# Attention tiles written out, queries decayed as they leave the transpose, state copies on ScalarE, five load buffers

## The chip, the cores and the metric

One core of a Trainium2 chip runs the whole program. The metric is the device time of one execution in microseconds (us), as the median of several runs.

## The reference

Three stages follow each other. The change touches the first.

```python
# stage 1: decayed linear attention, B=8, H=8, S=576, D=64
scores = scale * np.matmul(q, k.transpose(0, 1, 3, 2))
Dmat = np.where(rel >= 0, gamma[:, None, None] ** rel[None, :, :], 0.0)   # rel = i - j, gamma per head
x = np.matmul(scores * Dmat, v)            # -> 4608 tokens x 512
# stage 2: one of 8 experts per token, the largest of x @ w_gate + modality_bias
out[mask] = gate_w * (relu(x[mask] @ w1[e]) @ w2[e])
# stage 3
h = relu(x @ w_in);  out = (h * h) @ w_out
```

## The kernel before

**Tiles.** Stage 1 cuts the 4608 tokens into 36 tiles of 128. A batch row has 576 tokens, that is four and a half tiles, so nine tiles make a pair of rows. Tile 4 of each nine (the seam) holds the end of one row and the beginning of the next. There are four passes of nine tiles. The first is written out, the other three are a hardware loop on each engine (`pairs`). Tile t of pass g is number n = t - 9g.

**One tile.** gamma^(i-j) is split in two: q is multiplied by scale * gamma^i (table `decay_sb[:, n, 0]`), k by gamma^-j (`decay_sb[:, n, 1]`). Inside a tile the causal mask is then the only thing left, and all earlier tiles of the row come in through a running state k^T v. The steps, with their engines:

- SyncE loads k, q and v of a tile into one of three buffers `qkv` (L341). Before it reuses a buffer it waits until the outputs of the tile in it are done (`o_done`). A seam tile takes six transfers, two for each of k, q, v. In passes 1 and 2 a piece of the first expert's weights is loaded behind each of the first eight tiles (L354).
- GpSimd (POOL) multiplies k by its decay into `k_s` (L508), and scatters the finished rows of tile t-3 with an indirect transfer (`scatter`, L497).
- VectorE multiplies q by its decay into `q_s` (`scale_q`, L733), two tiles ahead.
- TensorE transposes `q_s` and `k_s` of the next tile into the banks `ps_qt` and `ps_kt` (L1089). ScalarE copies them out (L576, L577).
- TensorE makes the scores; VectorE masks them in two halves (L836). `add_state` adds k^T v to the state bank. `outputs` multiplies the masked scores by v and, except for the first tile of a pass, adds the eight products with the state.
- ScalarE copies the output bank into `xt_a` (L594). VectorE copies the state bank in two halves into `state_sb` (L858).
- Routing of the tile before: TensorE transposes `xt_a` back (L1111) and multiplies it by the gate weights (`gate_logits`). VectorE's `route_a` finds the expert (logits, top, neg_max, first, chosen, onehot, L790 to L802), ScalarE takes the exponential (`softmax_sum`, L611). TensorE ranks the tokens (`ranks`), VectorE's `route_b` turns that into places (L811 to L827). `gate_logits` writes the bank that `route_b` reads, and waits until its third operation, `base` (L814), is done.
- In the last two passes ScalarE and VectorE split a weight piece per tile (L598, L872).

**What sets the order.** Each engine runs its instructions in the order in which they are written below; semaphores join the engines. Nothing is reordered. All `mm` calls have the line of the helper, L1076.

Of the kernel before, what the change touches and what calls it, by code (L numbers as in the profile page):

```python
# [36 lines left out]
RING = 3  # L37

# [4 lines left out]


def pairs(eng, body):

    body(0, True)
    with eng.Fori(1, PAIRS) as g:
        body(g, False)
# [27 lines left out]


def next_pair(eng, g, do):

    if isinstance(g, int):
        do(g + 1)
    else:
        with eng.If(g < PAIRS - 1):
            do((g + 1).with_bounds(min_val=2, max_val=PAIRS - 1))


def first_weights(eng, g, n, do):


    if not isinstance(g, int) and n < KF:
        with eng.If(g > PAIRS - 3):
            last = g.with_bounds(min_val=PAIRS - 2, max_val=PAIRS - 1)
            do(last, (last - (PAIRS - 2)) * KF + n)
# [17 lines left out]
def routed_network(nc, q, k, v, modality, w_gate, mod_bias, w1, w2, w_in, w_out, decay, out):  # L112
# [26 lines left out]
    with ExitStack() as ctx:  # L139
# [67 lines left out]

        qkv = [at(f"qkv{r}", 6 * r, [P, 3, DIM]) for r in range(RING)]
        q_s = [at(f"q_s{r}", 18 + 2 * r, [P, DIM]) for r in range(RING)]
        k_s = [at(f"k_s{r}", 24 + 2 * r, [P, DIM]) for r in range(RING)]  # L210
        q_t = [at(f"q_t{r}", 42 + 2 * r, [P, HP, P]) for r in range(RING)]
        k_t = [at(f"k_t{r}", 48 + 2 * r, [P, HP, P]) for r in range(RING)]
        scores_sb = at("scores_sb", 54, [P, 2, HP, P])
        state_sb = at("state_sb", 58, [P, HP, P])
        wg_sb = at("wg_sb", 60, [P, KD, P])
        xt_a = at("xt_a", 62, [P, KD, P])
        x_row = [at(f"x_row{r}", 128 + 2.25 * r, [P, ROW]) for r in range(RING)]
# [12 lines left out]
        x_in = at("x_in", 135, [P, 2, ROW])  # L230
        xt_h = at("xt_h", 41, [P, KD, P], F32R)
        xt_l = at("xt_l", 43, [P, KD, P], F32R)
        hid = at("hid", 45, [P, FF])
        hidt_h = at("hidt_h", 49, [P, KF, P], F32R)
        hidt_l = at("hidt_l", 53, [P, KF, P], F32R)
        y_sb = at("y_sb", 57, [P, 2, DIM])
# [32 lines left out]
        q_loaded, k_loaded, v_loaded = ([sem(f"{a}_loaded{r}") for r in range(RING)] for a in "qkv")  # L269
        q_scaled, k_scaled = sem("q_scaled"), sem("k_scaled")  # L270
        qk_transposed, q_t_ready, k_t_ready = sem("qk_transposed"), sem("q_t_ready"), sem("k_t_ready")
# [9 lines left out]
        seam_begun = sem("seam_begun")  # L281
# [35 lines left out]
        DMAS = [2 if n == SEAM else 1 for n in range(PAIR)]  # L317
        DMAS_PAIR = [sum(DMAS[r::RING]) for r in range(RING)]
# [3 lines left out]
        def loaded(g, n):  # L322

            return 16 * (DMAS_PAIR[n % RING] * g + sum(DMAS[n % RING:n + 1:RING]))

# [4 lines left out]
        def _(sp):  # L330
            def load_pair(g, first):
                for n in range(PAIR):
                    r = n % RING
                    if not (first and n < RING):

                        sp.wait_ge(o_done, PAIR * g + n - RING + 1)
                    parts = ([(0, SEAM * P, EDGE, 0), (1, 0, P - EDGE, EDGE)] if n == SEAM
                             else [(0, n * P, P, 0)] if n < SEAM else [(1, n * P - SEQ, P, 0)])
                    for a, src, arrived in ((1, k_v, k_loaded), (0, q_v, q_loaded), (2, v_v, v_loaded)):
                        for b, s0, rows, p0 in parts:  # L340
                            sp.dma_start(qkv[r][p0:p0 + rows, a, :].rearrange("p (h d) -> p h d", h=HEADS),  # L341
                                         src[2 * g + b, s0:s0 + rows]).then_inc(arrived[r], 16)
                    if not first and n < KF:

                        with sp.If(g < 2):
                            load_piece(w1_raw[:, n // 2, n % 2 * 512:(n % 2 + 1) * 512],
                                       w1_v[first_expert, :, n // 2, n % 2 * 512:(n % 2 + 1) * 512])
                        with sp.If(g == 2):
                            if n == 0:
                                sp.wait_ge(first_loaded, 16 * KF)  # L350
                            load_piece(w2_raw[:, n, :], w2_v[first_expert, :, n, :])
# [4 lines left out]
            load_pair(0, True)  # L356
            sp.wait_ge(first_known, 3)
            first_expert = sp.value_load(first_i[0:1, 0:1], min_val=0, max_val=EXPERTS - 1)
            with sp.Fori(1, PAIRS) as g:
                load_pair(g, False)  # L360
# [116 lines left out]
        def _(pool):  # L477
# [13 lines left out]
            def scatter(t, n):  # L491

                r = n % RING
# [6 lines left out]
            def scale_pair(g, first):  # L500
                for n in range(PAIR):
# [16 lines left out]
            for t in range(TILES - 3, TILES):  # L518
                scatter(t, t % RING)
# [857 lines left out]
```

## Time and profile before

| | |
|---|---|
| time, median of 3 runs | 1546.24 us (1544.14 to 1548.19) |
| the profiled execution | 1552.6 us, span 1551.0 us |
| TensorE busy | 97% of the span |
| VectorE, ScalarE, POOL busy | 40%, 28%, 8% |
| mean granted TensorE clock | 0.992 |

Busy shares are means over three stages. The attention stage ends near 280 us of the span, and its numbers are read from views of that stretch. A busy TensorE is not one at its peak, since matmuls are pipelined and their ends are modelled. The core, the program and the inputs are the same in all runs.

### The profile page before, as it was taken

To read this page: it belongs to the slowest core of one execution; us is meant where nothing else is said; L and a number is where in the kernel's file an instruction comes from. 1 tells how busy PE (TensorE), PEld (TensorE's weight loads), DVE (VectorE), ACT (ScalarE), POOL (GpSimd) and SP (SyncE) were. 2 spreads that over 40 slices of the span, in tenths; PEclk is the share of its full clock that TensorE was granted. 3 is DMA by queue.
4 is the path that set the end of the run, shared out by engine and by line. 5 is a ranking of instruction groups with operands and counts; after the bars stand their busy time and mean duration, and the time that the engine had idled before them with its cause. 6 is when DMAs were issued, how large, how long until landed. Compare 5 with 4: busy or idle time off the path is not lost.

```text
span 1551.0 us, 26022 instructions
## 1 busy us (share of the span) xinstructions
PE 1502.0 (97%) x8533; PEld 1254.5 (81%) x8534; DVE 627.4 (40%) x1363; ACT 426.8 (28%) x772; POOL 125.8 (8%) x134
## 2 busy tenths in 40 slices
PE   7998889899999999999999999999999999999999
PEld 6887778688888888887788888888888888888887
DVE  5888878452322522232443232232323223232322
ACT  3333434231211311111442232222323222232322
POOL 3333222110000000000000000000000000000000
PEclk9999999999999999999999999999999999999999
DMA  7776764651111111111321010010101001010000
GB/s 141 178 184 163 171 143 97 235 190 47 41 48 41 41 41 47 42 41 62 124 75 55 1 41 14 0 54 0 54 0 54 0 0 54 0 54 0 27 0 27
DMA packets 151286, 100.21 MB, mean 65 GB/s; under 512 B 117084, under 2 KB 125440, under 8 KB 151232
## 3 DMA queue, kind: packets, MB, share of 16 engines
q1 hardware_dynamic: 142416, 71.77, 18.0%
q0 software_dynamic: 7952, 27.68, 4.8%
q8 instruction: 23, 0.38, 0.1%
q10 hardware_dynamic: 864, 0.14, 0.1%
q14 instruction: 31, 0.25, 0.1%
HBM read 68.71 MB, written 30.85 MB: 64 GB/s over the span
## 4 chain that ended last, share of the span: by engine, by line
PE 85%; DMA 5%; DVE 4%; issue 3%; SPq 1%; ACT 0%; DVEq 0%; ACTq 0%; POOLq 0%
PE bank L1076 80%; DMA qkv<-in_q 4%; PE bank L1244 2%; PE bank L1215 1%; DVE first L797 1%; PE bank L1293 1%; DVE scores_sb L836 1%; SPq L341 1%; PE bank L1089 1%; DVE state_sb L858 0%; PE bank L1111 0%; DMA y_in<-y_rows 0%; DMA x_sorted<-x_row,place_i 0%; DVE top L793 0%; DVE onehot L802 0%
## 5 line engine op out<-in xcount | busy, mean ns | idle before, releaser
L1076 PE MATMUL bank<-x2t_h,w2nd 128*128 128x512 f32 x1152 | 378.3, 391 | 0.9 <-DVE x2t_l L1037 0.9
L1076 PE MATMUL bank<-w2nd,sq_h 128*128 128x512 f32 x1152 | 357.1, 391 | 0.0
L1044 DVE TENSOR_TENSOR sq<-relu 128x512 f32<-128x512 f32 x144 | 99.7, 692 | 521.0 <-ACT relu L695 520.9
L1076 PEld LDWEIGHTS bank<-x2t_h,w2nd 128*128 128x128 f32 x1152 | 217.4, 189 | 46.5 <-issue 1.2
L1076 PEld LDWEIGHTS bank<-w2nd,sq_h 128*128 128x128 f32 x1152 | 214.5, 188 | 46.1 <-issue 2.5
L695 ACT ACTIVATE relu<-bank 128x512 f32<-128x512 f32 x144 | 86.2, 598 | 553.5 <-PE bank L1076 553.5
L1076 PE MATMUL bank<-x2t_l,w2nd 128*128 128x512 f32 x576 | 224.9, 390 | 0.0
L1076 PE MATMUL bank<-w2nd,sq_l 128*128 128x512 f32 x576 | 224.4, 390 | 0.0
L1076 PEld LDWEIGHTS bank<-x2t_l,w2nd 128*128 128x128 f32 x576 | 108.6, 189 | 22.6
L1076 PEld LDWEIGHTS bank<-w2nd,sq_l 128*128 128x128 f32 x576 | 108.0, 188 | 22.6
L1076 PE MATMUL bank<-w_h,xt_h 128*128 128x512 f32 x296 | 119.4, 403 | 2.5 <-DVE xt_l L885 2.5
L1076 PE MATMUL bank<-w_h,hidt_h 128*128 128x512 f32 x296 | 119.0, 402 | 1.9 <-DVE hidt_l L982 1.9
L1076 PE MATMUL bank<-w_h,xt_l 128*128 128x512 f32 x296 | 116.4, 393 | 0.0
L1076 PE MATMUL bank<-w_h,hidt_l 128*128 128x512 f32 x296 | 116.0, 392 | 0.0
L1076 PE MATMUL bank<-w_l,xt_h 128*128 128x512 f32 x296 | 115.8, 391 | 0.0
L1076 PE MATMUL bank<-w_l,hidt_h 128*128 128x512 f32 x296 | 115.2, 389 | 0.0
L1049 DVE TENSOR_TENSOR sq_l<-sq,sq_h 128x512 fp32r<-128x512 f32 x144 | 99.8, 693 | 13.0
L702 ACT ACTIVATE sq_h<-relu 128x512 fp32r<-128x512 f32 x144 | 91.2, 633 | 4.6
L635 ACT ACTIVATE hidt_h<-bank 128x512 fp32r<-128x512 f32 x74 | 40.2, 595 | 180.6 <-PE bank L1244 175.7
L1006 DVE TENSOR_SCALAR y_sb<-bank,meta 128x512 f32<-128x512 f32 x37 | 27.8, 751 | 147.3 <-issue 133.2
L890 DVE TENSOR_SCALAR hid<-bank 128x512 f32<-128x512 f32 x37 | 25.6, 691 | 126.1 <-PE bank L1076 126.0
L549 POOL DMA_INDIRECT y_rows<-y_sb,meta x37 | 37.3, 1008 | 402.8 <-DVE y_sb L1006 402.8
(153 smaller groups left out, 1689.0 us busy)
## 6 DMA issues: line engine op xcount, KB each, us to landing
x_in<-x_sorted SPq DMA_DIRECT2D x37, 260.0 KB, 2.7
y_in<-y_rows SPq DMA_DIRECT2D x36, 256.0 KB, 3.7
out<-out_sb SPq DMA_DIRECT2D x36, 256.0 KB, 2.1
qkv<-in_k SPq DMA_DIRECT2D x32, 256.0 KB, 3.3
qkv<-in_q SPq DMA_DIRECT2D x32, 256.0 KB, 4.1
qkv<-in_v SPq DMA_DIRECT2D x32, 256.0 KB, 4.4
w_raw<-in_moe_w POOLq DMA_DIRECT2D x4, 2048.0 KB, 10.9
w_raw<-in_moe_w SPq DMA_DIRECT2D x16, 256.0 KB
```

Source lines behind the costliest of these rows:

```text
L341: sp.dma_start(qkv[r][p0:p0 + rows, a, :].rearrange("p (h d) -> p h d", h=HEADS), src[2 * g + b, s0:s0 + rows]).then_inc(arrived[r], 16)
L549: pool.indirect_dma_start(y_rows, bass.IndirectOffsetOnAxis(ap=meta[:, u, 0:1].bitcast(I32), axis=0), y_sb[:, u, :], None).then_inc(y_stor ...
L635: act.activation(hidt_h[:, 4 * j:4 * j + 4, :].rearrange("p k i -> p (k i)"), PT[j][:], ACT.Copy)\
L695: act.activation(relu2[:, c % 2, :], PH2[c % 2][:], ACT.Relu).then_inc(relu2_ready, 1)
L702: act.activation(sq_h[:, c % 2, :], relu2[:, c % 2, :], ACT.Square).then_inc(sq_h_ready, 1)
L797: dve.scalar_tensor_tensor(out=first8[:], in0=logits[:], scalar=top[:, 0:1], in1=down8[:], op0=ALU.is_equal, op1=ALU.mult).then_inc(route_ ...
L890: dve.tensor_scalar(hid[:, 512:1024], PH[1][:], 0.0, None, ALU.max).then_inc(hid_ready[1], 1)
L1006: dve.tensor_scalar(y_sb[:, u, :], PY[:], meta[:, u, 1:2], None, ALU.mult).then_inc(y_ready, 1)
L1044: dve.tensor_tensor(sq[:, c % 2, :], relu2[:, c % 2, :], relu2[:, c % 2, :], ALU.mult).then_inc(sq_ready, 1)
L1049: dve.tensor_tensor(sq_l[:, c % 2, :], sq[:, c % 2, :], sq_h[:, c % 2, :], ALU.subtract).then_inc(sq_l_ready, 1)
L1076: return nc.tensor.matmul(*args, skip_group_check=True, **kw)
L1244: ins = nc.tensor.transpose(PT[j][:, m * P:(m + 1) * P], hid[:, c * P:(c + 1) * P], ident[:])
```

## The change

- The loops are gone: all 36 tiles are written out on every engine.
- q is no longer scaled before the transpose. TensorE transposes it straight from `qkv`, and VectorE multiplies the transposed bank by `decay_t` on the way out (`queries_t`), one tile ahead, between the masks and `route_b`. A seam tile takes two such multiplies, since its table columns lie apart.
- `decay_t` is a transposed table of 576 columns. It is made once at the start: ScalarE spreads the decay of five tiles over the heads' columns (`spread_decay`), TensorE transposes each (`transpose_decay`), VectorE copies them (`decay_columns`). Three are made ahead of tile 0, two behind its scores and masks.
- The state copies move from VectorE to ScalarE (`next_state`), behind `xt_a`. `softmax_sum` moves behind them.
- q and k have a transpose semaphore each. `q_t` and `k_t` have two buffers instead of three.
- There are five load buffers instead of three. A load waits for the outputs of the tile five before.
- Several tensors lie at other addresses.

```diff
-            def load_pair(g, first):
-                for n in range(PAIR):
-                    r = n % RING
-                    if not (first and n < RING):
-
-                        sp.wait_ge(o_done, PAIR * g + n - RING + 1)
+            def load_tile(t):
+                r, g, n = t % IN_RING, t // PAIR, t % PAIR
+                if t >= IN_RING:
+
+                    sp.wait_ge(o_done, t - IN_RING + 1)
...
+            def spread_decay(n):
+                act.activation(spread[:, n, :].rearrange("p (h d) -> p h d", h=HEADS),
+                               decay_sb[:, n, 0, :].unsqueeze(2).broadcast_to([P, HEADS, HD]), ACT.Copy)\
+                   .then_inc(decay_spread, 1)
...
+            def next_state(t):
+
+                act.wait_ge(state_done, states(t) // 2 + 1)
+                act.wait_ge(o_done, t + 1)
+                for w in range(2):
+                    half = slice(w * HD, (w + 1) * HD)
+                    act.activation(state_sb[half, :, half],
+                                   ps_state[half, 0:HP * HD].rearrange("p (m d) -> p m d", m=HP), ACT.Copy)\
+                       .then_inc(state_ready, 1)
+
+            act.wait_ge(decay_loaded, 16)
+            for n in range(SPREADS):
+                spread_decay(n)
+            keys_t(0)
+            act.wait_ge(zeroed, ZEROED)
+            for t in range(TILES):
+                if t > 0:
+                    x_rows(t - 1)
+                if t + 1 < TILES:
+                    keys_t(t + 1)
+                i = t % PAIR + (t // PAIR - (PAIRS - 2)) * KF
+                if t // PAIR >= PAIRS - 2 and t % PAIR < KF:
+                    first_piece_high(i)
+                x_columns(t)
+                if t % PAIR < PAIR - 1:
+                    next_state(t)
+                if t > 0:
+                    softmax_sum(t - 1)
...
+            def queries_t(t):
+                dve.wait_ge(q_transposed, t + 1)
+                pos = t * P % SEQ
+                parts = [(0, EDGE), (EDGE, P)] if is_seam(t) else [(0, P)]
+                for i0, i1 in parts:
+                    at0 = (pos + i0) % SEQ
+                    dve.tensor_tensor(q_t[t % T_RING][:, :, i0:i1],
+                                      ps_qt[:].rearrange("p (m i) -> p m i", m=HP)[:, :, i0:i1],
+                                      decay_t[:, :, at0:at0 + i1 - i0], ALU.mult).then_inc(q_t_ready, 1)
...
+            for t in range(TILES):
+                mask_scores(t)
+                if t == 0:
+                    decay_columns(3)
+                    decay_columns(4)
+                    dve.wait_ge(decay_t_ready, SPREADS)
+                if t + 1 < TILES:
+                    queries_t(t + 1)
+                if t >= 2:
+                    route_b(t - 2)
+                if t == 1:
+                    set_bias()
+                if t // PAIR >= PAIRS - 2 and t % PAIR < KF:
+                    first_piece_low(t % PAIR + (t // PAIR - (PAIRS - 2)) * KF)
+                if t > 0:
+                    route_a(t - 1)
...
+            def transpose_q(t):
+                pe.wait_ge(q_loaded[t % IN_RING], loaded(t))
+                if t > 0:
+                    pe.wait_ge(q_t_ready, q_t_parts(t - 1))
+                for m in range(HP):
+                    ins = nc.tensor.transpose(ps_qt[:, m * P:(m + 1) * P], qkv[t % IN_RING][:, 0, m * P:(m + 1) * P], ident[:])
+                ins.then_inc(q_transposed, 1)
...
+            transpose_decay(0)
+            transpose_decay(1)
+            transpose_decay(2)
+            transpose_q(0)
+            transpose_k(0)
+            for t in range(TILES):
+                scores(t)
+                if t == 0:
+                    transpose_decay(3)
+                    transpose_decay(4)
```

How the instructions stand on VectorE from the end of `route_a` in tile 2 to the place in tile 3 where q is scaled, before:

```order
L802 TENSOR_SCALAR onehot<-down,chosen 128x8
L858 COPY state_sb<-bank 64x4x64 x2
L836 TENSOR_TENSOR scores_sb<-bank,causal 128x512 x2
L811 TENSOR_TENSOR place<-bank,base 128x8
L813 TENSOR_TENSOR place8m<-place,onehot 128x8
L814 TENSOR_TENSOR base<-base,bank 128x8
L816 TENSOR_REDUCE place_f<-place8m 128x1
L821 CAST place_i<-place_f 128x1
L822 COPY x_row_68<-token_i 128x1
L825 TENSOR_SCALAR total<-sum_all 128x1
L827 RECIPROCAL x_row_68<-total 128x1
L733 TENSOR_TENSOR q_s_53<-qkv_50,decay_sb 128x512
```

The same stretch now, up to `base`:

```order
L808 TENSOR_SCALAR onehot<-down,chosen 128x8
L838 TENSOR_TENSOR scores_sb<-bank,causal 128x512 x2
L731 TENSOR_TENSOR q_t_57<-bank,decay_t 128x4x64 x2
L816 TENSOR_TENSOR place<-bank,base 128x8
L818 TENSOR_TENSOR place8m<-place,onehot 128x8
L819 TENSOR_TENSOR base<-base,bank 128x8
```

The state copies are gone from ahead of the masks, and the multiply of q (here for tile 4, a seam tile, so in two parts) stands ahead of `place` and `base` instead of behind `route_b`.

On ScalarE, from one copy of the output bank (`xt_a`) to the next, before:

```order
L594 ACTIVATE xt_a<-bank 128x512
L605 ACTIVATE x_row_69<-bank 128x512
L576 ACTIVATE q_t_58<-bank 128x512
L577 ACTIVATE k_t_61<-bank 128x512
L611 ACTIVATE probs_e,sum_all<-logits,neg_max 128x8
L594 ACTIVATE xt_a<-bank 128x512
```

The same stretch now:

```order
L584 ACTIVATE xt_a<-bank 128x512
L592 ACTIVATE state_sb<-bank 64x4x64 x2
L579 ACTIVATE probs_e,sum_all<-logits,neg_max 128x8
L573 ACTIVATE x_row_66<-bank 128x512
L562 ACTIVATE k_t_60<-bank 128x512
L584 ACTIVATE xt_a<-bank 128x512
```

The copy of q is gone, two half-height state copies stand behind `xt_a`, and the exponential (`probs_e`) stands behind them instead of right ahead of the next `xt_a`.

## Rows read from the trace of the kernel before

**Rows 1.** Chain that ended last, 60 to 163 us: start us, us, what.

```profile
100.57 0.37 SPq L341
101.03 3.98 DMA qkv<-in_q
...
114.16 0.37 SPq L341
```

**Rows 2.** Timeline, ScalarE, 0 to 280 us: start us, us, instruction, idle before it.

```profile
16.89 0.60 ACT L594 ACTIVATE xt_a<-bank 128x512 f32<-128x512 f32 x1 [1.37 <-PE bank L1076]
...
64.94 0.60 ACT L594 ACTIVATE xt_a<-bank 128x512 f32<-128x512 f32 x1 [0.88 <-PE bank L1076]
...
271.67 0.60 ACT L594 ACTIVATE xt_a<-bank 128x512 f32<-128x512 f32 x1 [0.79 <-PE bank L1076]
```

**Rows 3.** Waits, 0 to 280 us: who waited for whom, us, times, longest.

```profile
DVE q_s L733 <- DMA qkv<-in_q: 23.5, 26, 5.2
...
PE bank L1076 <- DVE base L814: 17.7, 21, 4.1
...
PE bank L1111 <- ACT xt_a L594: 9.2, 7, 2.1
...
DVE scores_sb L836 <- issue: 8.3, 2, 4.5
```

**Rows 4.** Windows: stretch, its length, each engine's busy time, PEclk, DMA share, GB/s.

```profile
100.00:135.00 35.00, 33.08 (x390) 29.15 (x390) 31.02 (x96) 13.94 (x31) 11.83 (x11) 1.00 0.78 187
...
143.00:146.40 3.40, 3.40 (x33) 3.02 (x32) 3.26 (x8) 0.99 (x3) 2.42 (x2) 0.55 0.24 80
```

**Rows 5.** Timeline of one ordinary tile, 113.9 to 120.7 us.

```profile
113.92 1.16 PE L1076 MATMUL bank<-q_t,k_t 64*128 64x128 f32 x16
...
114.83 0.88 DVE L858 COPY state_sb<-bank 64x256 f32<-64x256 f32 x2
...
115.74 1.29 DVE L836 TENSOR_TENSOR scores_sb<-bank,causal 128x512 f32<-128x512 f32 x2
...
116.58 0.69 PE L1076 MATMUL bank<-qkv,k_s 128*64 128x64 f32 x16
...
116.94 0.15 DVE L811 TENSOR_TENSOR place<-bank,base 128x8 f32<-128x8 f32 x1
...
117.43 1.16 PE L1076 MATMUL bank<-wg_sb,xt_a 128*128 128x128 f32 x8 [0.16 <-DVE base L814]
...
118.57 0.69 DVE L733 TENSOR_TENSOR q_s<-qkv,decay_sb 128x512 f32<-128x512 f32 x1 [0.38 <-DMA qkv<-in_q]
...
119.00 1.14 POOL L497 DMA_INDIRECT x_sorted<-x_row,place_i  x1 [4.60 <-DVE x_row L827]
...
119.64 1.62 DVE L797 SCALAR_TENSOR_TENSOR first<-logits,top,down 128x8 f32<-128x8 f32 x1
...
120.17 1.05 POOL L508 TENSOR_TENSOR k_s<-qkv,decay_sb 128x512 f32<-128x512 f32 x1
...
120.63 1.16 PE L1076 MATMUL bank<-q_t,k_t 64*128 64x128 f32 x16
```

**Rows 6.** Three lines by themselves: duration ns min/median/max, first and last start.

```profile
L836 DVE TENSOR_TENSOR scores_sb<-bank,causal x64: 680/686/693, 12.6 to 267.3; 128x512 f32<-128x512 f32 x64
...
L733 DVE TENSOR_TENSOR q_s<-qkv,decay_sb x36: 684/693/2187, 6.4 to 256.6; 128x512 f32<-128x512 f32 x36
...
L497 POOL DMA_INDIRECT x_sorted<-x_row,place_i x36: 967/1132/1467, 28.4 to 278.4; - x36
```

**Rows 7.** Timeline of the start, 10 to 13 us.

```profile
10.42 2.08 PE L1076 MATMUL bank<-q_t,k_t 64*128 64x128 f32 x16 [1.27 <-ACT k_t L577]
...
12.43 1.12 PE L1089 MATMUL bank<-ident,q_s 128*128 128x128 f32 x4
12.63 1.29 DVE L836 TENSOR_TENSOR scores_sb<-bank,causal 128x512 f32<-128x512 f32 x2 [1.23 <-PE bank L1076]
...
13.34 1.06 PE L1089 MATMUL bank<-ident,k_s 128*128 128x128 f32 x4
```

More of the change, by code:

```diff
@@ L76, in expert_tiles @@
             last_tiles(i)
[L79 to L94, printed above, removed]
 def groups(eng, group):
@@ L205, in at @@
             return nc.alloc_sbuf_tensor_at(name, shape, dt, offset=start + int(kib * 1024))
[L208 to L217, printed above, removed]
+        qkv = [at(f"qkv{r}", 6 * r, [P, 3, DIM]) for r in range(IN_RING)]
+        k_s = [at(f"k_s{r}", 30 + 2 * r, [P, DIM]) for r in range(RING)]
+        q_t = [at(f"q_t{r}", 36 + 2 * r, [P, HP, P]) for r in range(T_RING)]
+        k_t = [at(f"k_t{r}", 40 + 2 * r, [P, HP, P]) for r in range(T_RING)]
+        scores_sb = at("scores_sb", 44, [P, 2, HP, P])
+        state_sb = at("state_sb", 48, [P, HP, P])
+        wg_sb = at("wg_sb", 50, [P, KD, P])
+        xt_a = at("xt_a", 52, [P, KD, P])
+        x_row = [at(f"x_row{r}", 128 + 2.0625 * r, [P, ROW]) for r in range(RING)]
+        decay_t = at("decay_t", 134.1875, [P, HP, SEQ])
+        spread = at("spread", 144, [P, SPREADS, DIM])
         pad_rows = at("pad_rows", 176, [P, EXPERTS, ROW])
@@ L762, in _ @@
             dve.tensor_copy(base[:], region[:]).then_inc(s_dve0, 1)
+            for n in range(3):
+                decay_columns(n)
+            dve.wait_ge(decay_t_ready, 3)
+            queries_t(0)
             dve.wait_ge(s_setup_dma, 48)
@@ L786, in route_a @@
                 dve.wait_ge(logits_done, t + 1)
-                if not (isinstance(t, int) and t == 0):
+                if t > 0:
                     dve.wait_ge(exp_done, t)
@@ L1107, in transpose_x @@
                 pe.wait_ge(xt_ready, t + 1)
-                if not (isinstance(t, int) and t == 0):
+                if t == 0:
+                    pe.wait_ge(decay_t_ready, SPREADS)
+                else:
                     pe.wait_ge(x_ready, t)
@@ L1114, in ranks @@
             def ranks(t):
-                if isinstance(t, int) and t == 0:
+                if t == 0:
                     pe.wait_ge(s_dve0, SETUP)
@@ L1123, in gate_logits @@
                 pe.wait_ge(xt_ready, t + 1)
[L1124 removed]
+                if t == 0:
                     pe.wait_ge(s_setup_dma, 48)
@@ L1146, in add_state, with outputs @@
                         head = slice(m * P + w * HD, m * P + (w + 1) * HD)
-                        ins = mm(ps_state[half, m * HD:(m + 1) * HD], k_s[r][rows, head], qkv[r][rows, 2, head],
+                        ins = mm(ps_state[half, m * HD:(m + 1) * HD], k_s[t % RING][rows, head], qkv[r][rows, 2, head],
                                  start=(n in (0, SEAM) and m == 0), stop=True)
                 ins.then_inc(state_done, 1)
-            def outputs(g, n, t):
-                r = n % RING
+            def outputs(t):
+                r, n = t % IN_RING, t % PAIR
                 pe.wait_ge(scores_masked, 2 * t + 2)
-                pe.wait_ge(v_loaded[r], loaded(g, n))
-                if not (isinstance(t, int) and t == 0):
+                pe.wait_ge(v_loaded[r], loaded(t))
+                if t > 0:
                     pe.wait_ge(xt_ready, t)
@@ L1197, in _ @@
-            pairs(pe, pair_body)
+            transpose_decay(0)
[3 more added lines that the diff above has]
+            transpose_k(0)
+            for t in range(TILES):
+                scores(t)
+                if t == 0:
+                    transpose_decay(3)
+                    transpose_decay(4)
+                if t == 1:
+                    pe.wait_ge(mod_ready, 1)
+                    nc.tensor.transpose(ps_route[:, 3 * P:3 * P + TILES], mod_rows[:], ident[0:TILES, 0:TILES])\
+                      .then_inc(mod_transposed, 1)
+                if t > 0:
+                    transpose_x(t - 1)
+                if t + 1 < TILES:
+                    transpose_q(t + 1)
+                    transpose_k(t + 1)
+                if t >= 2:
+                    ranks(t - 2)
+                if t % PAIR < PAIR - 1:
+                    add_state(t)
+                if t > 0:
+                    gate_logits(t - 1)
+                outputs(t)
```

322 lines of the change are left out of this document (127 added, 195 removed).

## The prediction, made before the change was run

> **What bounds the kernel now.** I read three things in this order: the chain that ended last, the start times of one eviction that every tile has, and one ordinary tile in order of time.
>
> The chain says where the first 280 us go. In the attention stage it runs round a ring that covers two tiles: the end of a tile's outputs lets SyncE issue the load of the tile three ahead; the q part lands 3.98 us after its issue; VectorE scales it, then runs the routing step that was queued behind it, and two tiles later the next pass starts [rows 1]. It starts at 100.57 and again at 114.16, so 13.59 us for two tiles. A reader should see that the transfer is inside the ring: with three buffers a load can't be asked for before a slot is free.
>
> The eviction of the output bank (xt_a) starts at 16.89 for the first tile and at 271.67 for the last [rows 2]. That is 254.78 us for 35 tiles, 7.28 each. Tiles 0 to 7, in the written-out first pass, take (64.94 - 16.89) / 7 = 6.86 each. So the stage has an ordinary pace near 6.8 and something irregular on top.
>
> The waits name the irregular part [rows 3]: VectorE stood 23.5 us before q_s for loads, and 8.3 us in two stalls at the mask ahead of which no producer is named (one is at the turn from pass 1 to 2, the other from 2 to 3). TensorE stood 17.7 us for `base` and 9.2 us for xt_a. After such stalls the granted clock fell: 0.55 on average from 143.0 to 146.4, against 1.00 from 100 to 135 [rows 4]; the first is mostly the lower of the two levels (1.2 and 2.4 GHz), the second the upper. Such stretches come back later in the stage.
>
> The ordinary tile [rows 5], with S the start of its scores (113.92), next S at 120.63: a pace of 6.71. Masks start at S+1.82, since the state copies (114.83) are queued ahead of them; place8 follows 1.20 later, and the gate product starts 0.49 after that, at S+3.51. TensorE stood idle 0.16 there. So TensorE's own work would need 6.71 - 0.16 = 6.55: it is almost full, and no change to the other engines can give more than this plus the irregular part.
>
> **The change, part by part.**
>
> *State copies off VectorE.* The masks need no longer queue behind them. They can start when the scores are done: in tile 0 they started at 12.63, 0.13 after the end of scores (10.42 + 2.08) [rows 7]. That is S + 1.16 + 0.13 = S+1.29 instead of S+1.82.
>
> *queries_t ahead of route_b.* This is new between masks and gate product. It reads one bank and one table, 128x512, as a mask multiply does. Those took 686 ns (680 to 693) [rows 6], and two of them put place8 1.20 behind, so each costs 0.60 of queue time. The gate product thus starts at S + 1.29 + 1.20 + 0.60 + 0.49 = S+3.58, 0.07 later than now. Pace: 6.71 + 0.07 = 6.78. That VectorE loses two copies per tile gives nothing by itself in the ordinary tile: the 0.53 it frees is spent on the multiply that moves into the same place. The old q_s multiply (118.57) sat later, off this path.
> The Trainium skill (VectorE: DVE Perf Modes, the section on the TRN2 errata) gives a VectorE instruction with a PSUM source 62 cycles at 0.96 GHz more than one from SBUF. By it queries_t costs an estimated 0.065 us more than q_s and the sum would be 2.3 us smaller; the trace does not show it here, where the mask from PSUM has a median of 686 ns and q_s from SBUF 693 [rows 6].
>
> *The other loop, VectorE and POOL.* After place8 come the rest of route_b, the scatter (119.00), k_s (120.17), and `first`, which starts at 119.64 and ends only with k_s. From place8 to the end of `first` is 119.64 + 1.62 - 116.94 = 4.32; chosen, onehot and the hand-over add about 0.48 before a mask can start. With 1.80 from mask to place8 this loop needs 6.60, for a scatter of 1.14. Just under 6.78. It decides in the three tiles that open a pass after the first, whose outputs lack the eight state matmuls (about 1.1): they can't go to 5.7, and I take 6.60. A seam tile has its query multiply in two halves; 0.1 for each of four.
>
> *State copies and order on ScalarE.* A 128x512 copy takes 0.60 [rows 2], and VectorE needs 0.88 for the two state copies (114.83) [rows 5]. So two on ScalarE take at most 1.2; I take 0.9. Behind xt_a they end near S+1.6, at the latest S+1.9. The next user is add_state, behind the transposes, which now starts at S+2.66 (116.58) [rows 5]. That covers 0.8 to 1.1 us; without it TensorE would wait. softmax_sum moves behind xt_a and the copies, so xt_a no longer stands behind an exponential that waits for VectorE, which is what the 9.2 us of waits for xt_a were in good part. x_rows moves back by a tenth or so, which nothing waits for. Hence nothing.
>
> *Five load buffers.* A load is issued on the end of the tile five before, and k_s, its first user, needs it three tiles later, some 20 us against a landing of 4. The 23.5 us go. What is late next is the chain above. Three loads of 256 KB per tile at the 187 GB/s moved from 100 to 135 take 4.2 us, under 6.78. SyncE's weight pieces stay behind the same tiles.
>
> *Written-out tiles.* The two stalls of 8.3 us go with the loop turns, and so should the slow stretches behind them. I take straight code at the price of tiles 0 to 7, where no such stall is.
>
> *The start.* Five spreads on ScalarE (128x512, so about 0.6 each), twelve transposes and three table copies stand before the first query multiply. The spreads wait for the decay table only, so they run while q is on its way; I take 0.4 us later for the first scores. Behind them eight more transposes: four start-to-start are 0.91 at the early pace (12.43 to 13.34) [rows 7], so 1.8, or half of that if TensorE is at full speed by then. In all 1.2, between 0.2 and 3.
>
> *Sum.* 32 x 6.78 + 3 x 6.60 + 0.4 = 237.2 for 35 tiles, against 254.8: -17.6. Start +1.2. The stages behind are untouched and move along. -16.4. The profiled execution took 1552.6 (span 1551.0), so it would take 1536.2; it lies 6.4 above the median of the runs, 1546.24, so I forecast 1546.2 - 16.4 = 1529.8, say 1530.
>
> **Rivals.**
>
> A, *TensorE becomes the bound.* If the masks start sooner than 0.13 behind the scores and the multiply is cheap, the pace is 6.55: 35 x 0.23 = 8 more, 1522. Against: the 0.60 spacing is steady in every mask.
>
> B, *the VectorE and POOL loop decides.* Scatters range from 0.97 to 1.47 [rows 6], and each 0.1 more lengthens that loop by 0.1. At 6.95 to 7.0 in most tiles the gain is 16.4 - 7 = 9: 1537 to 1540. For: its slack is 0.18. Against: 1.14 is an ordinary one, with a median of 1.132.
>
> C, *nothing much changes.* The loads could be late for bandwidth, not for buffers, or straight code could starve as the loop did. Then the irregular part stays: 1546 to 1548. Against: 4.2 of 6.78, and 6.86 in the written-out pass.
>
> D, *slower: the query multiply is held.* It stands before `base`, on which the gate product and so everything waits. q_s reached 2187 ns where a k_s of POOL ran beside it [rows 6], and `first` takes 1.62 for 8 columns [rows 5]. If queries_t were held so, 1.63 instead of 0.60 of queue time, the pace would be 7.8: 35 x 1.03 = 36 lost, 16 gained, 1566. It decides from a spacing of 0.60 + 16.4 / 35 = 1.07 on. Against: POOL works from S+5.1 to S+7.3, the multiply runs at S+2.5 to S+3.2, and the masks never went over 693.
> The Trainium skill (SBUF — State Buffer, Who interferes with whom) says that a VectorE instruction with two SBUF inputs contends with a GpSimd one that reads SBUF, and one with at most one SBUF input does not. By it q_s could be held and queries_t can't; the trace agrees, 2187 against 693.
>
> **How the numbers follow.** The forecast, 1524 to 1536: 0.60. A 0.12, B 0.14, C 0.06, D 0.08. Likeliest 1530. For 8 in 10 the range runs from A, with a little at the start gained back, to B and the near edge of C: 1519 to 1542; D and most of C are left out. The unknown costs fit inside: pace from 6.55 (-8) to 7.0 (+8), start -1 to +1.8. A measurement of this kernel can tell about 0.3% (4.6 us) from no change. Faster by more (below 1541.6) is forecast, A and B: 0.86. Within: 0.06. Slower: 0.08.
>
> **What would show it.** In the changed profile xt_a evictions lie 6.7 to 6.9 apart, with no gap over 8 at the turns of the passes (tiles 9, 18, 27) or two tiles behind a seam. No wait for loads ahead of k_s or the q transposes past the start. TensorE's longest wait is for `base`, 0.2 per tile. queries_t 0.69, no maximum over 0.75. State copies on ScalarE 0.4 to 0.5, and no wait of add_state for them. Clock 1.00 to the end of the stage. First xt_a near 18. I am wrong if add_state waits for ScalarE, if `first` ends later than the next scores, or if stalls without a named producer are back in straight code.

## The result and the profile after

The changed kernel takes 1528.69 us (median of 4 runs, 1527.39 to 1530.48), the kernel before 1545.32 beside it (4 runs, 1544.14 to 1548.19). The ratio is 0.9884, with a 95% interval of 0.986 to 0.9908. So it is faster by 1.2%, 16.6 us, where 16.4 was forecast. The profiled execution took 1527.57, with a span of 1526.0 and a mean granted clock of 0.999 (0.992 before). Two single runs far longer than the others of the same kernel, 3852.19 us of the kernel before and 2520.72 of experiment 9, are left out of the ratios below.

Engine totals of the changed kernel, from its page: busy us, share of the span, instructions.

```profile
PE 1493.1 (98%) x8553; PEld 1247.9 (82%) x8554; DVE 614.5 (40%) x1308; ACT 433.7 (28%) x805; POOL 120.8 (8%) x134
```

The totals tell little. VectorE is at 40% as before; what changed is where its instructions stand. The stage is read from its output evictions, the rows that answer to [rows 2]. Timeline of ScalarE in the changed kernel:

```profile
15.24 0.60 ACT L584 ACTIVATE xt_a<-bank 128x512 f32<-128x512 f32 x1 [0.84 <-PE bank L1071]
...
69.18 0.60 ACT L584 ACTIVATE xt_a<-bank 128x512 f32<-128x512 f32 x1 [3.61 <-PE bank L1071]
74.86 0.60 ACT L584 ACTIVATE xt_a<-bank 128x512 f32<-128x512 f32 x1 [2.53 <-PE bank L1071]
81.94 0.60 ACT L584 ACTIVATE xt_a<-bank 128x512 f32<-128x512 f32 x1 [3.94 <-PE bank L1071]
...
249.33 0.60 ACT L584 ACTIVATE xt_a<-bank 128x512 f32<-128x512 f32 x1 [3.86 <-PE bank L1071]
```

From first to last are 234.09 us for 35 tiles, 6.69 each, against 254.78. The second, third and fourth of these lines show the turn from the first pass to the second: 5.68 into tile 9, which has no state products, then 7.08. The other two turns are 5.69 and 7.30, 5.69 and 7.31. There is no gap over 8 anywhere.

An ordinary tile of the changed kernel, which answers to [rows 5]:

```profile
108.88 1.16 PE L1071 MATMUL bank<-q_t,k_t 64*128 64x128 f32 x16
...
110.09 1.29 DVE L838 TENSOR_TENSOR scores_sb<-bank,causal 128x512 f32<-128x512 f32 x2 [0.43 <-PE bank L1071]
...
111.30 0.68 DVE L731 TENSOR_TENSOR q_t<-bank,decay_t 128x512 f32<-128x512 f32 x1
...
111.90 0.15 DVE L816 TENSOR_TENSOR place<-bank,base 128x8 f32<-128x8 f32 x1
...
112.47 1.13 PE L1071 MATMUL bank<-wg_sb,xt_a 128*128 128x128 f32 x8 [0.24 <-DVE base L819]
...
113.84 1.01 POOL L485 DMA_INDIRECT x_sorted<-x_row,place_i  x1 [4.67 <-DVE logits L796]
...
114.11 1.85 DVE L803 SCALAR_TENSOR_TENSOR first<-logits,top,down 128x8 f32<-128x8 f32 x1
...
114.88 1.05 POOL L494 TENSOR_TENSOR k_s<-qkv,decay_sb 128x512 f32<-128x512 f32 x1
...
115.64 1.16 PE L1071 MATMUL bank<-q_t,k_t 64*128 64x128 f32 x16
```

S is 108.88 and the next S 115.64: a pace of 6.76. Masks start at S+1.21, the query multiply 1.21 later, `place` 0.60 behind that, the gate product at S+3.59, and TensorE stood idle 0.24 ahead of it. The irregular part is gone. Waits of the changed kernel, 0 to 265 us, against [rows 3]:

```profile
DVE scores_sb L838 <- PE bank L1071: 18.6, 31, 2.0
...
PE bank L1071 <- DVE base L819: 13.2, 35, 1.1
...
POOL k_s L494 <- DMA qkv<-in_k: 8.8, 4, 3.1
```

The only waits for a load are k_s's four, all ahead of 20 us. VectorE now waits for TensorE's scores instead of being late for them, and TensorE waits for `base` 35 times for 13.2 us, mostly 0.24 a tile: regular where before it was irregular. A window of the changed kernel, with the columns of [rows 4], shows the granted clock at 1.00, the upper level:

```profile
60.00:130.00 70.00, 65.98 (x781) 58.31 (x781) 56.93 (x177) 28.25 (x71) 23.14 (x23) 1.00 0.79 194
```

Three lines by themselves, with the columns of [rows 6]: the query multiply never went over 692 ns, a state copy takes 372 (0.77 for a pair with what lies between), and the scatter's median fell from 1132 to 1008.

```profile
L731 DVE TENSOR_TENSOR q_t<-bank,decay_t x40: 411/680/692, 9.1 to 238.7; 128x512 f32<-128x512 f32 x32, 128x256 f32<-128x256 f32 x8
...
L592 ACT ACTIVATE state_sb<-bank x64: 364/372/383, 15.7 to 244.1; 64x256 f32<-64x256 f32 x64
...
L485 POOL DMA_INDIRECT x_sorted<-x_row,place_i x36: 967/1008/1149, 26.9 to 256.0; - x36
```

The two traces differ by 25 us, the medians by 16.6. That is the first thing to settle, and experiment 1 does.

### The profile page after: what moved, and what is told of

It reads as the page before. It is cut to its first block, busy times and chain, and to the rows that moved or that the text cites. A ratio compares the mean times of both kernels' runs of the same rounds, so it can differ in the third digit from the quotient of the medians.

```text
span 1526.0 us, 24960 instructions
## 1 busy us (share of the span) xinstructions
PE 1493.1 (98%) x8553; PEld 1247.9 (82%) x8554; DVE 614.5 (40%) x1308; ACT 433.7 (28%) x805; POOL 120.8 (8%) x134
## 3 DMA queue, kind: packets, MB, share of 16 engines
q1 hardware_dynamic: 142416, 71.77, 18.1%
## 4 chain that ended last, share of the span: by engine, by line
PE 91%; DVE 6%; issue 1%; DMA 1%; SPq 1%; ACT 0%; POOL 0%; POOLq 0%; DVEq 0%; ACTq 0%
PE bank L1071 87%; DVE scores_sb L838 3%; PE bank L1253 2%; DVE q_t L731 1%; PE bank L1224 1%; PE bank L1302 1%; DVE place8m L818 0%; SPq L353 0%; DVE onehot L808 0%; PE bank L1080 0%; DVE first L803 0%; DMA y_in<-y_rows 0%; DMA y_rows<-y_sb,meta 0%; DVE place L816 0%; DVE base L819 0%
## 5 line engine op out<-in xcount | busy, mean ns | idle before, releaser
L1071 PE MATMUL bank<-w_h,xt_h 128*128 128x512 f32 x296 | 119.4, 403 | 2.5 <-DVE xt_l L880 2.5
```

The costliest lines, as they stand in the source:

```text
L1071: return nc.tensor.matmul(*args, skip_group_check=True, **kw)
```

## The experiments

All runs below are of one core. The ratio of each is against runs of the kernel before on the same chip, whose median was 1546.7 to 1547.5 in the three sets that were timed.

**1. The kernel before once more, unchanged.**

> The kernel before, unchanged, profiled once more. The first profiled execution took 1552.6 us, 6.4 above the median, and the sum was made against it. Theory: its surplus lies in the length of the irregular stalls and in half-speed stretches, which differ from run to run, so this one ends the attention stage (last xt_a) some us before 271.67 and has another number of half-speed stretches. Rival: the profile itself costs the kernel before 6 us that ordinary executions do not pay: then the last xt_a is at 271 again and the time near 1552.

It took 1546.99. Waits of this second trace of the kernel before, 0 to 280 us:

```profile
DVE q_s L733 <- DMA qkv<-in_q: 22.0, 28, 4.7
```

And its first 265 us in one window, then the first 272 us of the trace that the prediction was made from. Both windows end just behind the last xt_a and hold the same instructions, as the counts in brackets show:

```profile
0.00:265.00 265.00, 231.78 (x2697) 203.49 (x2698) 215.79 (x698) 103.03 (x231) 83.94 (x91) 0.99 0.68 158
```

```profile
0.00:272.00 272.00, 236.91 (x2697) 208.30 (x2698) 216.74 (x698) 103.01 (x231) 83.04 (x91) 0.97 0.67 154
```

The load waits are nearly as long, but the mean granted clock is 0.99 instead of 0.97, and TensorE is busy 231.78 us instead of 236.91 with the same 2697 records. So 5.1 of the 7.0 us between the two windows are the same matmuls taking longer, at the lower mean clock; the rest is idle time. The first xt_a is at 15.58 and the last at 264.70: 249.12 for 35 tiles, where the first trace had 254.78. Thus 5.7 of the 20.7 that the stage's 35 intervals seem to gain are a difference between two executions of the kernel before, most of it at the lower clock level. Behind the last xt_a the traces of all kernels here have 1275.8 to 1280.7 us left, a spread of its own.

**2. Three load buffers in the changed kernel.**

```diff
-IN_RING = 5
+IN_RING = 3
```

> The changed kernel with three load buffers instead of five, nothing else. Theory: once q goes to TensorE unscaled, a load has most of two tiles before its first user. It is issued 0.1 us behind the start of the scores (S), lands by about S+4.6, and the transposes of q read it at S+6.76+1.6. So three buffers are enough, except at seam tiles (six transfers, 1.3 us later) and where a weight piece is queued: 0 to +2 us against the changed kernel, 1529 to 1531. Rival, which is the step of the prediction that gave the 23.5 us of load waits to the five buffers: the waits come back, TensorE or POOL stands for loads in most tiles, +8 to +20, 1537 to 1549.

1528.7 (5 runs, 1527.44 to 1530.62), ratio 0.9891 (0.9877 to 0.9905): the same as with five. No load is waited for after 20 us. The rows show why; SyncE's issues and the transposes of q in the changed kernel with three buffers:

```profile
115.39 0.58 SPq L329 DMA_DIRECT2D qkv<-in_q  x1
...
116.46 0.60 PE L1089 MATMUL bank<-ident,qkv 128*128 128x128 f32 x4
```

The transpose at 116.46 is that of the tile ahead. The q asked for at 115.39 is first touched a pace later, at 116.46 + 6.76 = 123.2, by TensorE. With the 3.98 of [rows 1] it has landed near 119.4. In the kernel before the same load was awaited by VectorE's `scale_q`, two tiles ahead, which stood at 118.57 in the same place of its tile [rows 5]. So taking the multiply from ahead of the transpose to behind it takes the transfer out of the ring without another buffer. This kernel also has the state copies on ScalarE. No run has those, three buffers and the old way of q together, so that the copies have no part in it is argued from these rows: they stand neither between the outputs and the load nor between the load and its first user.

**3. The kernel before, written out.** Loops became Python loops and conditions were resolved; nothing else.

```diff
-    body(0, True)
-    with eng.Fori(1, PAIRS) as g:
-        body(g, False)
+    for g in range(PAIRS):
+        body(g, g == 0)
```

> The kernel before with its three loop passes written out and nothing else changed (three buffers, q scaled by VectorE ahead of the transpose, state copies on VectorE). Theory: the two stalls at the turns of the loop (8.3 us) go, and the half-speed stretches behind them (some 3 us): 1533 to 1536, with xt_a 6.86 apart on average and the load waits ahead of q_s still there. Rival: the loop costs nothing in ordinary runs because the loads set the pace anyway: 1544 to 1547.

1537.02 (5 runs, 1535.48 to 1538.82), ratio 0.9939 (0.9924 to 0.9953). Waits of the kernel before written out, 0 to 280 us:

```profile
DVE q_s L731 <- DMA qkv<-in_q: 23.3, 23, 5.3
```

The stalls at the mask without a producer are gone and the load waits are as long as they were. So two things were wrong with the kernel before, and this part cures one of them, for 9.7 us. The time is a little above the 1533 to 1536 expected, and the xt_a lie 6.97 apart where 6.86 was expected (243.96 us for 35). The Trainium skill (Runtime: NRT & Kernel Launch, Instruction fetch mechanics) says that a taken branch to a place outside the fetched window has to fetch it before execution goes on. The traces agree as far as they go: 8.3 us in two stalls at loop turns [rows 3], and none in straight code. That the stalls are such fetches no row here shows.

**4. The same with five load buffers.** Built on experiment 3; q is still scaled ahead of the transpose and the state copies are still VectorE's.

```diff
+IN_RING = 5
...
-        qkv = [at(f"qkv{r}", 6 * r, [P, 3, DIM]) for r in range(RING)]
+        qkv = [at(f"qkv{r}", 6 * r, [P, 3, DIM]) for r in range(IN_RING)]
...
-                        sp.wait_ge(o_done, PAIR * g + n - RING + 1)
+                        sp.wait_ge(o_done, PAIR * g + n - IN_RING + 1)
```

> The kernel before written out, as in the run that did only this (1537.0), with five load buffers instead of three; q is still scaled by VectorE ahead of the transpose. Theory: five buffers and the move of the q multiply are two cures for one illness. In the old order q is needed by VectorE 4.1 us after its load is asked for, so here the buffers do pay: the 23 us of waits ahead of q_s go, the pace falls from 6.97 to 6.7 or so with the state copies as the next limit, 8 us less: 1527 to 1531. Rival: the waits ahead of q_s were covered by the other work, as the changed kernel with three buffers suggests: 1535 to 1538.

1527.35 (4 runs, 1526.57 to 1527.59), ratio 0.9861 (0.9845 to 0.9878). It is no slower than the changed kernel, without its other two parts. No load is waited for after 20 us here either. So buffers or the unscaled transpose: either cures the load waits, and the second cure gives nothing (experiment 2 against the changed kernel, and experiment 7 against experiment 6 below). A tile of the second pass of this kernel:

```profile
115.00 1.16 PE L1074 MATMUL bank<-q_t,k_t 64*128 64x128 f32 x16
...
116.58 1.29 DVE L834 TENSOR_TENSOR scores_sb<-bank,causal 128x512 f32<-128x512 f32 x2
...
118.36 1.13 PE L1074 MATMUL bank<-wg_sb,xt_a 128*128 128x128 f32 x8
```

The masks start at S+1.58 behind the state copies, the gate product at S+3.36 with no idle time ahead: a pace of 6.53. In the last two passes VectorE also has a weight piece (`w_l`) and is late. A tile of the third pass, same kernel:

```profile
168.45 1.16 PE L1074 MATMUL bank<-q_t,k_t 64*128 64x128 f32 x16
...
172.09 1.13 PE L1074 MATMUL bank<-wg_sb,xt_a 128*128 128x128 f32 x8 [0.29 <-DVE base L812]
...
173.18 0.68 DVE L870 TENSOR_TENSOR w_l<-w_raw,w_h 128x512 fp32r<-128x512 f32 x1
```

**5. State copies back on VectorE in the changed kernel.** At the end of a tile, behind `route_a`, where they stood before.

```diff
                 x_columns(t)
-                if t % PAIR < PAIR - 1:
-                    next_state(t)
...
                 if t > 0:
                     route_a(t - 1)
...
+                if t % PAIR < PAIR - 1:
+                    next_state(t)
```

> The changed kernel with the two state copies back on VectorE, at the end of a tile's VectorE work as before. Theory: onehot ends 0.78 us behind the next S, the copies take 0.88, so the masks start near S+1.75 instead of S+1.21 and the gate product 0.5 later: pace 7.2 to 7.3 instead of 6.76, +16 to +19 us, 1545 to 1548. Rival: VectorE has the time (it was idle 0.4 per tile ahead of the masks), so at most 0.1 per tile, +3, 1532.

1542.58 (8 runs, 1539.89 to 1544.02), ratio 0.9971 (0.996 to 0.9981): 13.9 slower than the changed kernel, and a little below the 1545 to 1548 expected, since the masks came at S+1.59 and not S+1.75. A tile of this variant:

```profile
101.81 1.16 PE L1071 MATMUL bank<-q_t,k_t 64*128 64x128 f32 x16
...
102.50 0.87 DVE L848 COPY state_sb<-bank 64x256 f32<-64x256 f32 x2
103.40 1.29 DVE L826 TENSOR_TENSOR scores_sb<-bank,causal_seam 128x512 f32<-128x512 f32 x2
...
105.78 1.13 PE L1071 MATMUL bank<-wg_sb,xt_a 128*128 128x128 f32 x8 [0.62 <-DVE base L807]
```

Masks at S+1.59 instead of the changed kernel's S+1.21 push the gate product to S+3.97, so by 0.38, and TensorE waits 0.62 where it waited 0.24. From the first xt_a (17.19) to the last (264.12) are 246.93 us against 234.09, which is 12.8 of the 13.9. Without this part the new place of the query multiply would have eaten most of what the other parts bring: experiment 4 has the copies on VectorE too, with the multiply in its old place, and is 15.2 faster than this one.

**6. The query multiply behind `route_b`.** The changed kernel, with `queries_t` called one step later.

```diff
                 mask_scores(t)
...
-                if t + 1 < TILES:
-                    queries_t(t + 1)
                 if t >= 2:
                     route_b(t - 2)
+                if t + 1 < TILES:
+                    queries_t(t + 1)
```

> The changed kernel with queries_t moved behind route_b, so that base is read 0.6 us sooner. Theory: in the changed kernel only the place of the multiply keeps TensorE waiting (0.24 us ahead of the gate product per tile). Place starts at S+2.4, base is read by S+2.95, and TensorE comes to the gate product at S+3.35: pace 6.52, 35 x 0.24 = 8.4 us less, 1520.3. q_t is ready at S+4.3, needed at S+6.5. Rival: the loop over scatter, k_s and first (about 6.3 by the opening tiles of the passes) or the earlier scatter's collision with the multiply takes the wait's place: no gain, 1528 to 1530.

1521.14 (5 runs, 1519.16 to 1522.65), ratio 0.9835 (0.982 to 0.985): 7.6 faster than the changed kernel, and faster than both. A tile of this variant:

```profile
111.98 1.16 PE L1071 MATMUL bank<-q_t,k_t 64*128 64x128 f32 x16
...
113.19 1.29 DVE L838 TENSOR_TENSOR scores_sb<-bank,causal 128x512 f32<-128x512 f32 x2 [0.43 <-PE bank L1071]
...
114.75 0.17 DVE L816 TENSOR_TENSOR place<-bank,base 128x8 f32<-128x8 f32 x1 [0.27 <-PE bank L1071]
...
115.34 1.13 PE L1071 MATMUL bank<-wg_sb,xt_a 128*128 128x128 f32 x8
...
115.81 0.67 DVE L731 TENSOR_TENSOR q_t<-bank,decay_t 128x512 f32<-128x512 f32 x1
...
118.51 0.49 PE L1071 MATMUL bank<-q_t,k_t 64*128 64x128 f32 x4
```

Now `place` waits for TensorE and not the other way round; the gate product stands at S+3.36 with no idle time, and the pace is 6.53. That is TensorE's floor: 6.76 - 0.24 = 6.52 by the changed kernel's own tile. The multiply costs the same 0.67; only what is queued behind it differs.

**7. The kernel of experiment 4 with the state copies on ScalarE.**

```diff
-                    if not (first and n == 0):
-                        softmax_sum(t - 1)
...
                     act.activation(xt_a[:].rearrange("p m i -> p (m i)"), ps_o[:], ACT.Copy).then_inc(xt_ready, 1)
+                    if n < PAIR - 1:
+                        act.wait_ge(state_done, (PAIR - 1) * g + n + 1)
+                        for w in range(2):
+                            half = slice(w * HD, (w + 1) * HD)
+                            act.activation(state_sb[half, :, half],
+                                           ps_state[half, 0:HP * HD].rearrange("p (m d) -> p m d", m=HP), ACT.Copy)\
+                               .then_inc(state_ready, 1)
+                    if not (first and n == 0):
+                        softmax_sum(t - 1)
...
-                    if n < PAIR - 1:
-
-                        dve.wait_ge(state_done, PAIR_STATES * g + n + 1)
...
```

> The kernel before written out with five load buffers (1527.4), and its state copies moved to ScalarE behind xt_a, softmax_sum behind them, as in the changed kernel; q is still scaled by VectorE ahead of the transpose, behind route_b. Theory: in the run without this move the pace is 6.53 in passes 0 and 1, where TensorE is full, and 6.81 in passes 2 and 3, where VectorE also splits the weight pieces. The freed 0.88 us per tile of VectorE is worth something only there: 16 tiles x 0.28 = 4.5 us less, 1522 to 1524, pace 6.53 throughout. Rival: the passes with weight pieces are held by something else (POOL's hold on VectorE), then no gain, 1526 to 1528.

1521.48 (5 runs, 1518.58 to 1522.61), ratio 0.9832 (0.9811 to 0.9852). A tile with a weight piece, where experiment 4 had 0.29 of idle time:

```profile
170.34 1.16 PE L1073 MATMUL bank<-q_t,k_t 64*128 64x128 f32 x16
...
173.70 1.13 PE L1073 MATMUL bank<-wg_sb,xt_a 128*128 128x128 f32 x8
```

The pace of an ordinary tile is 6.53 in all passes. The state copies' move is worth 5.9 here, and 13.9 in the changed kernel. Most of it comes from the two passes with weight pieces: from first to last xt_a the trace is 7.4 shorter than that of experiment 4 (225.53 against 232.91), of which 5.3 behind tile 18. The other 2.1 lie in the first two passes, where nothing was expected: mainly at tile 5, behind the seam (6.52 instead of 7.05), and tile 10 (6.65 instead of 7.61). It is also as fast as experiment 6, so the transposed table isn't needed for the best time found.

**8. The exponential ahead of xt_a again, in the changed kernel.**

```diff
+                if t > 0:
+                    softmax_sum(t - 1)
                 x_columns(t)
                 if t % PAIR < PAIR - 1:
                     next_state(t)
-                if t > 0:
-                    softmax_sum(t - 1)
```

> The changed kernel with softmax_sum back ahead of xt_a and the state copies on ScalarE. Theory: neg_max of the tile before is ready 1.6 us before xt_a can start, so the exponential is over by then, and the order alone gives nothing once VectorE is not late: 1528 to 1530, no wait of TensorE for xt_a. Rival, the step of the prediction that put the 9.2 us of waits for xt_a down to this order in good part: 0.1 to 0.3 per tile come back, 1532 to 1539.

1529.02 (4 runs, 1527.46 to 1530.08), ratio 0.9871 (0.9854 to 0.9887): no difference from 1528.69. The exponential waits for VectorE and is still over before the outputs; xt_a's own wait, 20 to 262 us, is for TensorE:

```profile
ACT probs_e L579 <- DVE neg_max L801: 68.4, 36, 2.4
ACT xt_a L584 <- PE bank L1071: 36.0, 32, 1.1
```

**9. Sixteen unused transposes at the start of the kernel before.**

```diff
+            for w in range(16):
+                nc.tensor.transpose(ps_xt[:, w % 4 * P:(w % 4 + 1) * P], ident[:], ident[:])
```

> The kernel before with sixteen extra transposes of the identity on TensorE ahead of its first real work, into a bank that tile 0 does not use yet; nothing reads them. Theory: the changed kernel's first xt_a came 1.65 us sooner than before, not 1.2 later, because the transposes of the decay table keep TensorE busy from 5.1 us on and it runs at its upper level (2.4 GHz) by the scores of tile 0. Then the extra transposes alone do it here: the scores of tile 0 take 1.16 us instead of 2.08 and the first xt_a starts near 14.5 instead of 16.1 to 16.9. The whole time moves by 2 us at most. Rival: the start gained from what q no longer waits for (VectorE's multiply ahead of the transpose): then the scores of tile 0 still take about 2.1 us and the first xt_a stays above 16.

The whole kernel shows nothing: 1545.8 (10 runs, nine of them 1542.6 to 1554.93), ratio 0.999 (0.9972 to 1.0008). The trace shows the start. TensorE in this variant:

```profile
3.03 3.68 PE L1080 MATMUL bank<-ident 128*128 128x128 f32 x16 [3.03 <-POOL pad_rows L489]
...
10.03 1.16 PE L1076 MATMUL bank<-q_t,k_t 64*128 64x128 f32 x16 [1.27 <-ACT k_t L577]
```

The first scores take 1.16 instead of the 2.08 of [rows 7], and the first xt_a comes at 13.81 instead of 16.89. Windows over those scores, this variant first and then the kernel before (columns as in [rows 4]):

```profile
10.00:11.20 1.20, 1.17 (x17) 1.08 (x18) 1.09 (x9) 0.00 (x0) 0.15 (x1) 1.00 1.35 218
```

```profile
10.40:12.50 2.10, 2.08 (x17) 1.88 (x18) 1.01 (x9) 0.00 (x0) 0.06 (x1) 1.00 1.35 218
```

Same 17 records in 1.17 and in 2.08 us.

## Why the prediction came out as it did

**The total is right (1530 against 1528.69); several of its steps are not.** Their errors are of both signs, and that they cancel so well is luck (see the base of the sum).

*The ordinary tile: right, by two errors that cancel.* Masks start at S+1.21, not S+1.29. Spacing and multiply came as forecast, 1.81 against 1.80. From `place` to the gate product are 0.57, not 0.49. The gate product stands at S+3.59 (forecast 3.58), the pace is 6.76 (6.78). The step also saw that the 0.53 freed by the state copies is spent on the multiply. Experiment 6 puts a price on that: 7.6 us in all, for a multiply that stands at S+2.42 and could stand at S+3.83.

*State copies and the query multiply.* The forecast was 0.4 to 0.5 for a copy, measured 0.37; no add_state waits. The multiply from the bank has a median of 680 ns, where q_s from SBUF had 693, so it was not the dearer one. Its maximum is 0.69, so rival D (1566) fell on its own condition: the spacing was 0.60, and 1.07 was needed. Rival A's pace, 6.55, is reached in experiments 6 and 7 and not here. Rival B didn't come, as the scatter got shorter, not longer.

*Five load buffers: the 23.5 us were put down to the wrong part.* They went, but experiment 2 gives them without a buffer more, and experiment 4 with buffers and without the unscaled transpose. The step took each edit by itself and missed that two of them cure one wait. In a sum over the whole change this cost nothing; a reader who kept only the parts that the step credits would have kept one too many.

*Written-out tiles: right.* Experiment 3 gives 9.7 for it, more than the 8.3 of stalls, as the step had it.

*The opening tiles: forecast 6.60, came at 5.68 and then 7.08.* The step said that a tile that opens a pass can't go to 5.7; it did, and the loop showed one tile later. The two tiles of the first turn are 12.76, where the step had 6.60 + 6.78 = 13.38, and 12.99 and 13.00 in the other turns. The loop is real but shorter than 6.60. In the changed kernel around tile 9:

```profile
70.28 1.29 DVE L838 TENSOR_TENSOR scores_sb<-bank,causal 128x512 f32<-128x512 f32 x2 [0.42 <-PE bank L1071]
...
74.74 1.64 DVE L808 TENSOR_SCALAR onehot<-down,chosen 128x8 bf16<-128x8 f32 x1
...
75.29 1.05 POOL L494 TENSOR_TENSOR k_s<-qkv,decay_sb 128x512 f32<-128x512 f32 x1
...
76.29 1.27 DVE L838 TENSOR_TENSOR scores_sb<-bank,causal 128x512 f32<-128x512 f32 x2
```

Mask to mask is 6.01. Here it is `onehot` that ends with k_s (74.74 + 1.64 = 76.38, and 75.29 + 1.05 = 76.34); `first` was already over. From `place` (72.09) to there are 4.29, close to the 4.32 of the step, but the 0.48 that it added for `chosen`, `onehot` and the hand-over isn't there. At the second turn `first` is the one that is held, and mask to mask is 6.23 (130.38 to 136.61). There `first` ends at 136.24 and the next scores at 136.00, one of the prediction's own signs of being wrong, and TensorE waits 0.80 ahead of the gate product instead of 0.24. The three turns are 1.4 of the 3.1 by which 234.1 lies under 237.2. Another 0.6 is the last tile, at 6.16: it has no next tile to transpose, and the step took it at 6.78. The rest is the pace, and the seams, which cost nothing in sum (6.82 and 6.71) where 0.4 was put down for four.

*The start: forecast +1.2, came at -1.65 in this trace.* The first xt_a is at 15.24, not 18.1. The twelve table transposes stand ahead of the first scores:

```profile
5.11 3.05 PE L1080 MATMUL bank<-ident,spread 128*128 128x128 f32 x12 [5.11 <-ACT spread L556]
...
10.64 1.16 PE L1071 MATMUL bank<-q_t,k_t 64*128 64x128 f32 x16 [0.78 <-ACT k_t L562]
```

The scores behind them take 1.16 instead of 2.08; experiment 9 makes the same of the kernel before with transposes that compute nothing. A factor of 1.8 is near that between the two clock levels, and in the kernels without the extra transposes TensorE stood mostly idle ahead of the 2.08. But the column of the granted clock reads 1.00 over both, as the rows of experiment 9 show, so that it is the clock is a reading of the durations and not of that column. It isn't certain in every execution. Of the five traces of kernels with the table, three had scores of 1.16 (first xt_a 14.46 to 15.24) and two had 2.08 (16.90, 17.19), behind the same twelve transposes and, in four of the five, from the same 10.64 on. What decided between them is open. In the five traces of kernels without the table or the unused transposes they took 2.08, and the first xt_a came at 15.58 to 16.89, with a mean of 16.2. The mean of the five with the table is 15.8. So the term is about -0.4, not +1.2. The step had the extra work and left out what that work does to the speed of what follows.

*The order on ScalarE: no gain or loss, as forecast, but the reason is wrong.* The step said that the exponential ahead of xt_a was in good part what the 9.2 us of waits for xt_a were. Experiment 8 puts it back and they stay away. They came with the late loads, which made VectorE late and the exponential with it. In experiment 3, without loop turns but with late loads, they are still 8.6 us (8 waits, 20 to 262 us); in experiment 4, where no load is late, 0.7 (1 wait), and the exponential stands ahead of xt_a in both.

*The base of the sum.* From 1552.6 the terms gave 1536.2, and the trace of after took 1527.57. Against experiment 1's trace the 35 intervals would have given 237.2 - 249.1 = -11.9, and came at 234.1 - 249.1 = -15.0. With the second trace as the base, the same terms would have given -11.9 and +1.2, and a forecast of 1535.5. So two errors of like size kept 1530 right, by luck: a trace of before whose stage was 5.7 us longer than in the second, and terms (start 2.85; opening tiles, pace and seams 3.1) that were 6.0 too dear. What is left between the two traces, beyond the stage, is within the 1275.8 to 1280.7 that all traces show behind it.

*The parts in us.* Medians: before 1546.7 to 1547.5; written out 1537.0; with five buffers 1527.4; with the state copies moved as well 1521.5. The changed kernel takes the first two gains and gives the third away by where it puts the query multiply. What would shorten TensorE's own 6.52 was not tried.

## What to carry to other kernels

Where the bottleneck engine waits for one small instruction of another engine, look at what is queued ahead of it: the same multiply cost 7.6 us more ahead of `base` than behind it. When a change holds two edits that could each remove the same wait, price them together and try each alone. Take a second profile of the kernel before, before a sum is made on the first.

## What the runs showed that was not expected

- Work that computes nothing can make the matmuls behind it faster: sixteen transposes from 3.03 us on made the first scores 1.16 instead of 2.08. In a kernel of 1546 us the 1 to 3 us don't show.
- One execution of an unchanged kernel can spend 5.7 us more in a stage of 265 than another, most of it in the same 2697 matmul records, with a mean granted clock of 0.97 instead of 0.99.
- VectorE instructions of 8 columns whose inputs are in SBUF can be held until a POOL instruction ends: `first` took 215 ns by itself and 1.85 us here, `onehot` 1.64. The masks and the query multiply, which read a bank, never went over 693. The Trainium skill (SBUF — State Buffer, Who interferes with whom) says that two SBUF inputs contend with a GpSimd instruction that reads SBUF, and issue order decides who blocks. The traces agree where k_s alone is beside it: in the kernel before a k_s started at 183.22 and `first` at 183.29, and `first` took 1.01 and ended 0.03 behind k_s. At 114.11 `first` started ahead of k_s (114.88) and still ended behind it, but a scatter was running since 113.84. A scatter by itself holds too. The changed kernel's last tiles have one without a k_s behind it:

```profile
247.62 0.97 POOL L485 DMA_INDIRECT x_sorted<-x_row,place_i  x1 [5.37 <-DVE top L799]
...
248.13 0.43 DVE L808 TENSOR_SCALAR onehot<-down,chosen 128x8 bf16<-128x8 f32 x1
```

`onehot` took 0.43 instead of 0.23 and ended with the scatter, as it did in the traces of experiments 2 and 6. But `first`, at 247.69 beside the same scatter, took its usual 0.22, so it isn't held during all of it; which part holds is open.
